# Attention with nine query tiles per pair of heads, an fp32 product with V on two 64-column halves, and division on the output

### Which function is being tuned?

```python
q_pool = q.reshape(B, H, S // 2, 2, D).mean(axis=3)
scores = (1 / sqrt(D)) * matmul(q_pool, k^T)
attn = exp(scores - scores.max(-1, keepdims=True))
attn = attn / (attn.sum(-1, keepdims=True) + 1e-09)
x = matmul(attn, v)                  # 2 x 576 tokens of 8 x 64 = 512
# first layer: 4 experts, dense, 512 -> 1024 -> 512, weighted by domain_probs
# second layer: 8 experts, each token goes to the one with the highest logit
```

### What was edited?

Per pair there are nine tiles: the last 64 queries of both heads share one tile, with Q padded by zeros so that each head contributes its own 64 rows. The transposed exponentials are kept once, in fp32 (aT), and each transposed round is copied out once, round 0 by ScalarE and rounds 1 and 2 by VectorE. The product with V is an fp32 matmul of V (64 columns), the first 288 queries into the lower 64 rows of a PSUM bank and the other 288 into the upper 64. The exponentials are not divided; instead the reciprocals of the row sums are spread along columns on GpSimd, transposed on TensorE, and multiplied into the output. GpSimd prepares K and Q and splits x. The loops are unrolled, with other distances between stages. The diff, cut; the removed functions stand above:

```diff
 NH = BATCH * HEADS
 PAIRS = NH // 2
 KT_N = SEQ // P
-QT = [(t * P, min(P, QS - t * P)) for t in range(-(-QS // P))]
-TPH = len(QT)
-TPP = 2 * TPH
+FULL = QS // P
+XW = QS - FULL * P
+TPP = 2 * FULL + 1
+XT = FULL
 RPT = 3
 KPR = KT_N // RPT
...
+AW = QS + XW
+HALF = QS // 2
+LEAD = 3
+V_STEP = (5, TPP)
+N_STEP = (2, 3)
 SC = 3
 SW = SEQ // SC
...
+EARLY_PARTS = {7: range(0, 2), 8: range(2, 4)}
...
+        def tile_head(k):
+            return (0, k) if k < XT else (1, k - XT - 1)
+        def aT_cols(k, kts):
+            if k == XT:
+                return aT[:, kts, :, FULL * P:QS]
+            h, t = (0, k) if k < XT else (1, k - XT - 1)
+            return aT[:, kts, h, t * P:(t + 1) * P]
+        def q_cols(s, t):
+            return slice(t * P, (t + 1) * P) if s == 0 else slice((t + 1) * P, (t + 2) * P)
+        X_COLS = (slice(FULL * P, FULL * P + P), slice(0, P))
...
         turns = []
...
+        for g in range(TPP * PAIRS):
+            j, k = g // TPP, g % TPP
+            turns += [("T", g, r) for r in range(RPT)]
+            for s, when in enumerate(V_STEP):
+                if when % TPP == k and j >= when // TPP:
+                    turns += [("V", j - when // TPP, s)]
+            if k in N_STEP and j:
...
+                eng.wait_ge(S[f"a_out{r}"], i + 1)
+            elif kind == "V":
+                eng.wait_ge(S["o_low"], v_done(i, r))
+                eng.wait_ge(S["o_high"], v_done(i, r))
+            else:
+                eng.wait_ge(S[("y_main", "y_ready")[r]], i + 1)
+        def turn_view(g, r):
+            view = bank(("T", g, r))[:, 0:KPR * P].rearrange("p (i q) -> p i q", q=P)
+            return view if g % TPP != XT else view.rearrange("p i (h q) -> p i h q", h=2)
...
+            def load_v(n, s):
+                sp.dma_start(V[s][:], vr[n].rearrange("p (t d) -> p t d", d=DH)).then_inc(S[f"v_in{s}"], 16)
...
+            for n in range(2, NH):
+                s = n % 2
+                sp.wait_ge(S["k_lo"], n - 1)
+                sp.wait_ge(S["q_sum"], n - 1)
+                load_kq(n, s)
+                sp.wait_ge(S["o_ready"], n - 1)
+                load_v(n, s)
...
+            def score_part(g, chunks):
+                j, k = g // TPP, g % TPP
+                if g == XT and chunks[0] == 0:
+                    pe.wait_ge(S["pads_ready"], 4)
+                if chunks[0] == 0 and (k == 0 or k == XT):
+                    pe.wait_ge(S["k_lo"], 2 * j + (k == XT) + 1)
+                    pe.wait_ge(S["q_lo"], 2 * j + (k == XT) + 1)
+                if chunks[0] == 0:
+                    at_least(pe, S["exp_ready"], g - 1)
+                heads = ((0, X_COLS[0]), (1, X_COLS[1])) if k == XT else \
+                    ((tile_head(k)[0], q_cols(*tile_head(k))),)
+                for c in chunks:
                     keys = slice(c * SW, (c + 1) * SW)
...
+                    n = 0
+                    for s, cols in heads:
+                        for Q in (QTh, QTl):
+                            last = pe.matmul(scores[g % 2][:, c, 0:SW], Q[s][:, cols], KT[s][:, keys],
+                                             start=(n == 0), stop=(n == 2 * len(heads) - 1))
+                            n += 1
+                    if c == SC - 1:
+                        last.then_inc(S["s_ready"], 1)
+            def transpose_round(g, r):
                 if r == 0:
...
+                    pe.wait_ge(S["exp_ready"], g + 1)
+                turn = ("T", g, r)
+                bank_free(pe, turn)
                 for i in range(KPR):
                     kt = KPR * r + i
...
+                    last = pe.transpose(bank(turn)[:, i * P:(i + 1) * P], a[g % 3][:, kt * P:(kt + 1) * P], ident[:])
                 last.then_inc(S["t_ready"], 1)
...
+            def times_v(j, s):
+                newest = TPP * j + (XT, TPP - 1)[s] + 1
+                for r in range(RPT):
+                    pe.wait_ge(S[f"a_out{r}"], newest)
+                pe.wait_ge(S[f"v_in{s}"], 16 * (j + 1))
+                turn = ("V", j, s)
+                bank_free(pe, turn)
                 for kt in range(KT_N):
-                    for i, src in enumerate((aTh, aTl)):
-                        last = pe.matmul(O[:, 0:w], VV[s][:, kt, :], src[:, kt, q0:q0 + w],
-                                         start=(kt == 0 and i == 0), stop=(kt == KT_N - 1 and i == 1))
+                    for u in range(2):
+                        last = pe.matmul(bank(turn)[u * DH:(u + 1) * DH, 0:HALF], V[s][:, kt, :],
+                                         aT[:, kt, s, u * HALF:(u + 1) * HALF],
+                                         start=(kt == 0), stop=(kt == KT_N - 1))
                 last.then_inc(S["o_ready"], 1)
+            def spread_rinv(j, part):
+                pe.wait_ge(S["spread_ready"], 2 * (j + 1))
+                turn = ("N", j, part)
+                bank_free(pe, turn)
+                for i, t in enumerate((range(FULL), (XT,))[part]):
+                    last = pe.transpose(bank(turn)[:, i * P:(i + 1) * P], spread[:, t * P:(t + 1) * P], ident[:])
+                last.then_inc(S["nb_ready"], 1)
...
+            for g in range(LEAD):
+                score_part(g, range(SC))
+            for g in range(TPP * PAIRS):
+                j, k = g // TPP, g % TPP
+                for r in range(RPT):
+                    transpose_round(g, r)
+                    if g + LEAD < TPP * PAIRS:
+                        score_part(g + LEAD, (r,))
+                for s, when in enumerate(V_STEP):
+                    if when % TPP == k and j >= when // TPP:
+                        times_v(j - when // TPP, s)
+                if k in N_STEP and j:
+                    spread_rinv(j - 1, N_STEP.index(k))
+            pe.wait_ge(S["x_lo"], PAIRS - 1)
+            pe.wait_ge(S["exp_ready"], TPP * PAIRS)
+            for f in range(2):
+                up_tile(0, 0, f)
+            times_v(PAIRS - 1, 1)
+            spread_rinv(PAIRS - 1, 0)
+            spread_rinv(PAIRS - 1, 1)
+            for f in range(2, L1_BANKS):
+                up_tile(0, 0, f)
...
+            def exp_tile(g):
                 act.wait_ge(S["max_ready"], g + 1)
...
+                at_least(act, S["t_ready"], RPT * (g - 2))
+                j, k = g // TPP, g % TPP
+                act.activation(a[g % 3][:].rearrange("p (c k) -> p c k", c=SC), scores[g % 2][:, :, 0:SW], ACT.Exp,
+                               bias=negmax[:, k:k + 1], accum_out=total[:, j % 2, k:k + 1]) \
                     .then_inc(S["exp_ready"], 1)
...
+            def take_a(g):
+                act.wait_ge(S["t_ready"], RPT * g + 1)
+                copy(aT_cols(g % TPP, slice(0, KPR)), turn_view(g, 0)).then_inc(S["a_out0"], 1)
+            def take_o(j, s):
+                act.wait_ge(S["o_ready"], v_done(j, s))
+                if s == 0:
+                    at_least(act, S["y_ready"], j)
+                copy(o[s * DH:(s + 1) * DH, 0:HALF], bank(("V", j, s))[0:DH, 0:HALF]).then_inc(S["o_low"], 1)
+            act.wait_ge(S["kq_in0"], 64)
+            copy(KT[0][:], rawK[0][:]).then_inc(S["k_hi"], 1)
+            act.wait_ge(S["q_sum"], 1)
+            copy(QTh[0][:, 0:QS], qs[:], scale=SCALE).then_inc(S["q_hi"], 1)
+            exp_tile(0)
+            exp_tile(1)
+            for g in range(TPP * PAIRS):
+                j, k = g // TPP, g % TPP
+                for s, when in enumerate(V_STEP):
+                    if (when + 1) % TPP == k and j >= (when + 1) // TPP:
+                        take_o(j - (when + 1) // TPP, s)
+                take_a(g)
+                if g + 2 < TPP * PAIRS:
+                    exp_tile(g + 2)
+                if j == PAIRS - 1 and k in EARLY_PARTS:
+                    act.wait_ge(S["k_lo"], NH)
+                    act.wait_ge(S["q_lo"], NH)
+                    act.wait_ge(S["s_ready"], TPP * PAIRS)
+                    weights_hi(0, 1, EARLY_PARTS[k])
+            take_o(PAIRS - 1, 1)
...
+            def max_tile(g):
                 dve.wait_ge(S["s_ready"], g + 1)
...
+                dve.reduce_max(negmax[:, g % TPP:g % TPP + 1], scores[g % 2][:, :, 0:SW], axis=AX.XY,
                                negate=True).then_inc(S["max_ready"], 1)
...
+            def take_a(g, r):
+                dve.wait_ge(S["t_ready"], RPT * g + r + 1)
+                dve.tensor_copy(aT_cols(g % TPP, slice(KPR * r, KPR * (r + 1))), turn_view(g, r)) \
+                    .then_inc(S[f"a_out{r}"], 1)
+            def take_o(j, s):
+                dve.wait_ge(S["o_ready"], v_done(j, s))
+                if s == 0:
+                    at_least(dve, S["y_ready"], j)
+                dve.tensor_copy(o[s * DH:(s + 1) * DH, HALF:QS], bank(("V", j, s))[DH:P, 0:HALF]) \
+                    .then_inc(S["o_high"], 1)
+            def rinv_pair(j):
+                dve.wait_ge(S["exp_ready"], TPP * (j + 1))
+                dve.tensor_scalar(totale[:, 0:TPP], total[:, j % 2, 0:TPP], EPS, None, ALU.add) \
```

(266 more changed lines are left out.)

111 lines of the change are left out of this document (11 added, 100 removed).

### Where does the old version spend its time?

How to read it: one execution, slowest core, us unless ns; L and a number is a source line. 1 busy time by engine, 2 the same in 40 slices (tenths; PEclk the granted TensorE clock), 3 DMA queues, 4 the chain that set the end, 5 groups by cost and what they waited for, 6 DMA issues and landing times.

```text
span 1002.8 us, 14755 instructions
## 1 busy us (share of the span) xinstructions
PE 879.9 (88%) x4740; PEld 753.5 (75%) x4741; DVE 511.9 (51%) x901; ACT 435.0 (43%) x794; POOL 285.1 (28%) x166
## 2 busy tenths in 40 slices
PE   2888888888888879999999999999999709999996
PEld 2666666666666768898989898989898607878885
DVE  4788888888878854141414141314131322299225
ACT  4677777777777643030303031303131502278224
POOL 3766667766667521000000000000000040133112
PEclk9999999999999979999999999999999858999998
DMA  8333222234227221010201120012000062197510
GB/s 263 83 83 84 71 59 59 59 81 95 59 59 185 75 85 52 33 49 37 84 1 32 53 84 0 22 62 84 1 1 1 0 235 70 42 308 255 209 42 23
DMA packets 30095, 79.66 MB, mean 79 GB/s; under 512 B 4008, under 2 KB 4008, under 8 KB 30065
## 3 DMA queue, kind: packets, MB, share of 16 engines
q1 hardware_dynamic: 27104, 70.58, 23.9%
q0 software_dynamic: 2960, 8.68, 2.7%
HBM read 69.52 MB, written 10.78 MB: 80 GB/s over the span
## 4 chain that ended last, share of the span: by engine, by line
PE 76%; ACT 7%; issue 6%; DVE 6%; DMA 3%; POOL 1%; SPq 1%; ACTq 0%; POOLq 0%; DVEq 0%
PE L L337 20%; PE L L400 20%; PE ring L322 7%; PE L L505 7%; PE L L479 6%; PE ring L309 4%; PE scores L290 4%; PE scores L291 3%; ACT a L550 2%; DVE aTl L700 2%; ACT aTh L514 2%; PE ring L307 1%; DMA xr<-sorted_rows 1%; ACT o_vl L514 1%; POOL sorted_rows L1069 1%
## 5 line engine op out<-in xcount | busy, mean ns | idle before, releaser
L1021 POOL TENSOR_TENSOR a<-a,rinv 128x1152 f32<-128x1152 f32 (+1 forms) x80 | 168.5, 2106 | 106.2 <-DVE rinv L754 104.1
L700 DVE TENSOR_TENSOR aTl<-ring,aTh 128x384 fp32r<-128x384 f32 (+1 forms) x240 | 118.5, 512 | 62.0 <-ACT aTh L514 60.6
L309 PE MATMUL ring<-ident,a 128*128 128x128 f32 (+1 forms) x672 | 110.4, 277 | 37.1 <-ACT o_vl L514 18.2
L514 ACT ACTIVATE aTh<-ring 128x384 fp32r<-128x384 f32 (+1 forms) x240 | 106.5, 458 | 70.9 <-PE ring L309 66.3
L619 ACT ACTIVATE hh<-L 128x384 fp32r<-128x384 f32 x96 | 46.6, 491 | 204.2 <-PE L L337 204.2
L337 PE MATMUL L<-xTh,w1h 128*128 128x384 f32 x384 | 131.2, 342 | 4.4 <-DVE hl L832 2.3
L337 PE MATMUL L<-xTl,w1h 128*128 128x384 f32 x384 | 130.8, 341 | 0.0
L337 PE MATMUL L<-xTh,w1l 128*128 128x384 f32 x384 | 130.6, 340 | 0.0
L1069 POOL DMA_INDIRECT sorted_rows<-acc,posi x9 | 10.7, 1186 | 415.0 <-DVE posi L924 412.6
L309 PEld LDWEIGHTS ring<-ident,a 128*128 128x128 f32 (+1 forms) x672 | 75.4, 145 | 64.9 <-DVE aTl L700 32.8
L832 DVE SCALAR_TENSOR_TENSOR hl<-L,hh 128x384 fp32r<-128x384 f32 x96 | 52.8, 557 | 125.4 <-ACT hh L619 125.4
(11 more groups left out here) (155 smaller groups left out, 1580.6 us busy)
## 6 DMA issues: line engine op xcount, KB each, us to landing
raw<-in_v SPq DMA_DIRECT2D x48, 512.0 KB, 5.9
raw<-in_w SPq DMA_DIRECT2D x32, 512.0 KB, 5.2
rawK<-in_kT SPq DMA_DIRECT2D x32, 288.0 KB, 5.1
rawQ<-in_qT SPq DMA_DIRECT2D x32, 288.0 KB, 5.8
sorted_rows<-filler SPq DMA_DIRECT2D x19, 257.0 KB, 9.4
rawV<-in_vr SPq DMA_DIRECT2D x16, 288.0 KB, 5.9
xr<-sorted_rows POOLq DMA_DIRECT2D x15, 257.0 KB, 3.0
out<-o,destc POOLq DMA_INDIRECT x13, 2.8
```

Of the source, the lines that this page charges most:

```text
L309: last = pe.transpose(o, src, ident[0:m, 0:m])
L514: return act.activation(o, i, ACT.Copy, **kw)
L700: return dve.tensor_tensor(o, i0, i1, op)
L1021: pool.tensor_tensor(a[t][0:m, :], a[t][0:m, :], rinv[0:m, t:t + 1].to_broadcast([m, SEQ]), ALU.mult).then_inc(S["norm_ready"], 1)
```

### What were the times without the change?

| | before |
|---|---|
| time, median of 3 runs | 1003.75 us (1002.01 to 1004.75) |
| span of the profiled execution | 1002.8 us |
| TensorE busy over the span | 879.9 us (88%) |
| TensorE weight loads | 753.5 us (75%) |
| VectorE busy | 511.9 us (51%) |
| ScalarE busy | 435.0 us (43%) |
| GpSimd busy | 285.1 us (28%) |

### What happened to the run time?

New time over old: 0.9599, so faster.

The changed kernel takes 962.99 us (median of 4 runs, 962.71 to 963.3) where the kernel before takes 1003.33 us beside it: a ratio of 0.9599, with a 95% interval of 0.9585 to 0.9612. It is faster by 40 us; 943 us was forecast, with a range of 920 to 990.

What follows compares the result with a forecast made beforehand. The prediction summed TensorE's work in attention to 33 us per pair, 34.5 with waits, against 42.6 before. Eight pairs save 65 us, less 5 us for the first and last pair, giving 943 us, range 920 to 990.

Steps and rivals of the forecast that it cites:

- The step that failed: GpSimd's preparation of K and Q from single buffers: about 9 us a head, should fit but leaves little slack.
- 1.5 us of waits per pair: TensorE in attention: about 1.5 us of waits left per pair on top of 33 us of work.
- pair of 34.5 us: Attention, one pair of heads: 33 us of TensorE work plus about 1.5 us of waits, against 42.6 us before.
- TensorE's work: Per pair 33 us: transposes and reciprocals 13 us, score matmuls 10.4, product with V 9.6.
- the prediction's prices: TensorE in attention: 0.15 us for each transpose, 0.173 us for each score matmul.
- The open term: fp32 product with V: two 0.134 us streams per record, halves running at the same time, 4.8 us a head, 9.6 per pair.
- The way to the other side: Product's column halves run one after the other: 9.6 us more per pair, 77 in all, about 1007 us; slower given 0.17.
- allowed for 10: If the product's halves run one after the other, some 10 us of waits hide under the longer product.
- First and last pair: Ends of attention: 5 us given back from the 65 us that eight pairs save.

### Why was the prediction right in direction and 20 us too hopeful?

The prediction gave 943 us, with a range of 920 to 990; the kernel took 963.0 us, 40 us less than before. Two things of about 80 and 40 us make up this number: emptying each transposed round only once is most of the gain, and TensorE waiting for K and Q that were loaded too late is the loss.

**What the change gained.** Most of it is that a transposed round is emptied once and not twice. In a variant of the changed kernel whose K and Q are loaded earlier, putting the second pass back raised the time by 56.5 us (924.3 to 980.8). Part of this is the order in which that experiment did the work: the exponential came behind three copies on ScalarE, and the score matmuls waited for it. The variant with early loads is 80.3 us faster than the kernel before. Of the 24 us that are left, about 18 lie in the steady pairs (40.6 us a pair with the second pass put back, 42.8 before) and the rest in the start. The steady part is the tile saved per pair and the reciprocals and divisions moved; how it divides between them was not measured.

**What the change lost.** 38.7 us, in a new wait and what follows it, and this is the main reason that it gained 40 us and not 80. In each pair of heads the second, odd head's K and Q were queued for loading behind a load of V that waits for an earlier product. From the end of that product it takes 9.2 us until they have landed and 9.4 us until GpSimd has prepared them, 18.6 in all, and TensorE is back at the odd head's scores after about 14.7 us. It stood still seven times, for 3.2 to 3.9 us, 24.4 us together. With V's load moved one place back in the queue, and nothing else, the waits are gone, a pair takes 33.5 us instead of 39.2, and the kernel took 924.3 us instead of 963.0.

**The clock.** Not all of this is standing still. Laid over the kernel with early loads, stretch by stretch, the seven pairs lose 26.1 us between the odd head's product and the first score behind the wait (24.4 us of it recorded as idle), and 14.8 us between that score and the next product, 15.85 to 17.07 us against 14.45 to 14.47. The sum is 40.9; the kernel with early loads gives 1.3 us of it back by a longer wait near its start. The work of the slower stretches is the same and the clock is what differs: the granted clock is 0.83 to 0.91 in them and 1.00 with early loads. As an estimate, 15.85 us at 0.91 miss 1.4 us of full clock, and 17.00 us at 0.84 miss 2.7; measured were 1.4 and 2.5 us more. In the 2.7 us after the wait at 179.8 us the granted clock is 0.50, the lower level of 1.2 GHz, and matmuls of 384 columns start 0.32 us apart instead of 0.17; TensorE had been busy before the wait and stood still for 3.94 us. Windows of the changed kernel before the wait, in it and after it:

```profile
170.00:175.80 5.80, 5.48 (x43) 3.44 (x41) 2.76 (x5) 1.70 (x3) 5.19 (x3) 1.00 0.00 0
175.80:179.80 4.00, 0.06 (x2) 0.04 (x1) 0.07 (x1) 1.71 (x4) 3.82 (x4) 0.95 0.84 220
179.80:182.50 2.70, 2.70 (x10) 2.60 (x11) 0.41 (x1) 0.00 (x0) 0.68 (x2) 0.50 0.97 213
182.50:190.00 7.50, 6.67 (x45) 5.65 (x43) 5.72 (x9) 3.61 (x6) 5.44 (x4) 0.98 0.03 6
```

Over six pairs the mean is 0.93, without the waits it is 1.00. The kernel before had a mean of 1.00 from 60 to 300 us; its waits there lasted 0.9 us at most. The Trainium skill, "TensorE: Matmul & The Clock Gate", Part 1, says that the full clock has to be earned by activity and is taken back after idleness; the trace agrees.

**The step that failed.** The prediction had seen the place: it wrote that GpSimd prepares K and Q from single buffers in about 9 us a head, "which should fit but leaves little slack". The 9 us were right (9.4). It did not add the loads in front of them nor look up what the loads wait for, and it set down 1.5 us of waits per pair where a stall of 3.7 us and a slower stretch of 2.1 us came on top. Its pair of 34.5 us became 39.2.

Without that one wait the pair takes 33.5 us, near the 34.5, but this is partly luck. TensorE's work was priced at 33 us and is 31.0: a transposed round with its two score matmuls takes 0.68 us where the prediction's prices give 0.80, and the product is a little cheaper too. The waits left beside the stall are 2.5 us and not 1.5.

**The open term, the product in fp32.** The prediction took two streams of 0.134 us for each of two records, halved because the two column halves run together: 4.8 us per head. It measured 4.51. Run one after the other the same matmuls took 7.94, so the overlap is real and gives a factor of 1.76. The Trainium skill, "TensorEngine Tiling (Array Packing)", Key Properties, says that different tiles can load and multiply in parallel; the trace agrees. The Trainium skill, "FP8 and Floating Point Precision", TensorE Precision Notes, gives true fp32 four passes; at 2.4 GHz that is an estimate of 18 x 4 x 288 / 2.4 = 8.64 us for halves one after the other. The run shows 7.94, somewhat less, and the measurement decides.

**The way to the other side.** The prediction named halves that run one after the other, at 1007 us (its own terms add up to 1010). Made so, the kernel took 979 us, still 2.6% faster than before: the product was priced at 9.6 us more per pair where it is 6.9, and of the 55 us that this makes in eight pairs only 16 show against the changed kernel. The other 39 were taken back where the longer product leaves the loads time: the stall at the odd head's scores shrank from 3.94 to 0.37 us where it was read, and the mean clock rose from 0.93 to 1.00. The prediction had allowed for 10.

**First and last pair.** The prediction gave back 5 us for them; instead they gained about 13. The start gained 7.4 (20.63 against 28.06 us at the first transpose of a tile), and only seven of the eight pairs have the stall, which is worth 5.8. So the error of 20 us is the difference of two larger ones: eight pairs of 39.2 us instead of 34.5 are 38 us too many, and the ends came out 18 us better than forecast. That they offset each other is luck. In the changed kernel the first transposes come behind the scores of three tiles, before behind those of four; what else helps was not separated.

### What carries over to other kernels?

When engines are relieved, the chain that was hidden behind them comes out: add up every step from the event that frees a buffer, through the wait in front of the load, the load and the preparation, to the first use, and compare the sum with the time that the faster loop leaves. In a queue that works in order, a load that waits for a late event holds up the loads behind it; put the ones with the early deadline first. A stall of TensorE can cost more than its length: here seven waits of 3.2 to 3.9 us, 24.4 us together, were followed by slower stretches that cost another 14.8 us.

### What was not expected of the hardware?

Two fp32 matmuls on different 64-column halves, issued in turn, ran 1.76 times as fast as on the same half (4.51 against 7.94 us for 18 matmuls of 288 columns). Each of seven waits of 3.2 to 3.9 us was followed by a stretch at half the clock, worth 1.4 to 2.6 us, while between 60 and 300 us the kernel before, whose waits there lasted at most 0.9 us, kept a mean of 1.00.
